# Two of the first six attention tiles turned by VectorE's block transpose and DMA moves instead of by TensorE

## The edit

Tiles 3 and 4 go the way that tiles 6 to 17 go: VectorE forms the reciprocals only, GpSimd multiplies the probabilities by them, VectorE transposes in blocks of 32 x 32, and eight DMA moves a tile put the blocks in place, all eight of tile 3 and four of tile 4 issued from SyncE, the other four of tile 4 from ScalarE. `attend_moved` leaves the two tiles' results in another order in PSUM, so ScalarE and VectorE take them out in two pieces each (`round_tokens`, `save_tokens`, `low_tokens`). V of the two tiles is laid out on the host accordingly. The order of TensorE's list changes in this stretch: the scores of tile 5 come earlier, inside unit 1, and into another bank; the products of tiles 3 and 4 with V come later, inside unit 3.

```diff
@@ -24,7 +24,8 @@
 RING = 10
 E = 4
 PH = 2 * E
-MOVES, TURNED_FROM = 8, TILES
+MOVES = 8
+MOVED = (3, 4) + tuple(range(TILES, 18))
 DM = 512
 
 
@@ -258,7 +259,20 @@
             return slot_p(t).rearrange("p (i h c) -> p h i c", i=2, h=HEADS)
 
         def moved_by(t):
-            return 16 * MOVES * (t - TURNED_FROM + 1)
+            return 16 * MOVES * (MOVED.index(t) // 2 + 1)
+
+        def turned_by(t):
+            return t + 1 - sum(m < t for m in MOVED)
+
+        def crossed_by(t):
+            return t + 1 if t < TILES else 2 * t - 4
+
+        def move_half(engine, t, b):
+            for i in range(2):
+                for j in range(2):
+                    to, at = BLK * b + 32 * j, BLK * b + 32 * i
+                    engine.dma_start(slot_p(t)[to:to + 32, 256 * i:256 * (i + 1)],
+                                     slot(t, 0)[at:at + 32, 256 * j:256 * (j + 1)]).then_inc(p_moved[t % 2], 16)
 
         def scored_by(w):
 
@@ -287,7 +301,7 @@
         kept_wo = nc.dram_tensor("kept_wo", [7, 3, P, 2, 2, 256], F32, kind="Internal").ap()
         kept_p = nc.dram_tensor("kept_p", [NT * E, P], F32, kind="Internal").ap()
         BA, BE, BC, BB = (0, 1), (2, 3), (4, 5), (6, 7)
-        UNIT_BANKS = ((0, 1), (2, 3), (0, 1), (6, 7), (0, 1), (6, 7), (4, 5), (6, 7))
+        UNIT_BANKS = ((0, 1), (2, 3), (0, 1), (6, 7), (2, 3), (6, 7), (4, 5), (6, 7))
 
         qk_in = [sem(f"qk_in{n}") for n in range(8)]
         v_in = [sem(f"v_in{n}") for n in range(8)]
...
@@ -438,13 +452,9 @@
                 sp.dma_start(slot(t, 2), v[t, :, :]).then_inc(v_in[qk_slot(t)], 16)
 
             def move_blocks(t):
-                sp.wait_ge(p_crossed, t - TURNED_FROM + 1)
+                sp.wait_ge(p_set, crossed_by(t))
                 for b in range(2):
-                    for i in range(2):
-                        for j in range(2):
-                            to, at = BLK * b + 32 * j, BLK * b + 32 * i
-                            sp.dma_start(slot_p(t)[to:to + 32, 256 * i:256 * (i + 1)],
-                                         slot(t, 0)[at:at + 32, 256 * j:256 * (j + 1)]).then_inc(p_moved, 16)
+                    move_half(sp, t, b)
 
             def load_a(j):
                 sp.dma_start(raw[:, j % 2, 0:1024], wab_in[j, :, 0:1024]).then_inc(raw_in[j % 2], 16)
@@ -530,6 +540,10 @@
                 for j in range(2, NPAIR):
                     sp.wait_ge(ab_lo, block_no(0, j - 1, 0))
                     load_ab(j)
+                    if j == 2:
+                        move_blocks(3)
+                        sp.wait_ge(p_set, crossed_by(4))
+                        move_half(sp, 4, 0)
                     if j > PLAIN:
                         for n in range(7):
                             store_block(0, j - 1, n)
...
@@ -689,7 +705,8 @@
                         load_w1s(w + 1, 2)
                     if T < NTH - 1 and w in (1, 3):
                         sp.wait_ge(scored, t + 1)
-                        sp.wait_ge(p_moved, moved_by(t))
+                        sp.wait_ge(p_moved[(t - 1) % 2], moved_by(t - 1))
+                        sp.wait_ge(p_moved[t % 2], moved_by(t))
                         load_qk(t + 1)
                         load_qk(t + 2)
                     sp.wait_ge(p3_made, 2 * Q + 2)
@@ -727,10 +744,15 @@
 
         @block.gpsimd
         def _(pool):
-            pool.memset(ident[:, :], 0.0).then_inc(ident_zero, 1)
-            pool.wait_ge(ident_zero, 1)
+            pool.memset(ident[:, :], 0.0).then_inc(pool_done, 1)
+            pool.wait_ge(pool_done, 1)
             pool.affine_select(out=ident[:, :], in_=ident[:, :], compare_op=ALU.not_equal, fill=1.0, base=0,
-                               pattern=[[-1, P]], channel_multiplier=1).then_inc(ident_set, 1)
+                               pattern=[[-1, P]], channel_multiplier=1).then_inc(pool_done, 1)
+            for t in (3, 4):
+                pr = slot_p(t).rearrange("p (h n) -> p h n", h=HEADS)
+                pool.wait_ge(rec_set, t + 1)
+                pool.tensor_tensor(pr, pr, rowrec[:, t % 2, :].unsqueeze(2).to_broadcast([P, HEADS, BLK]),
+                                   ALU.mult).then_inc(pool_done, 1)
 
         @block.tensor
         def _(pe):
@@ -757,7 +779,7 @@
 
             def attend(t, bank, column=0):
                 pe.wait_ge(v_in[qk_slot(t)], 16 * loads(t))
-                pe.wait_ge(pT_set, t + 1)
+                pe.wait_ge(pT_set, turned_by(t))
                 for m in range(2):
                     for b in range(2):
                         for u, r in ((0, 0), (1, 1), (0, 1), (1, 0)):
@@ -854,9 +876,9 @@
                     if p == 3:
                         pe.wait_ge(exp_done, TILES)
                     if p == 4:
-                        pe.wait_ge(pT_set, TILES)
+                        pe.wait_ge(xf_set, 4)
                     if p == 6:
-                        pe.wait_ge(xf_set, TILES - 1)
+                        pe.wait_ge(xf_set, TILES)
                     if p in (2, 3, 5, 6, 7):
                         pe.wait_ge(a_saved, p - 1)
                 for m in halves:
...
@@ -1253,7 +1277,7 @@
             pe.wait_ge(exp_done, 2)
             score(3, 4, 256)
             keep_warm_wide(1)
-            pe.wait_ge(ident_set, 1)
+            pe.wait_ge(pool_done, 2)
             turn_p(0, 0)
             keep_warm_wide(3)
             keep_warm(2)
@@ -1276,23 +1300,20 @@
             first_unit(0)
             first_unit(1)
             first_unit(2)
-            make_unit(1)
-            turn_p(3, 4)
-            make_unit(2, (0,))
-            pe.wait_ge(a_saved, 2)
-            pe.wait_ge(g_plain, 2)
-            pe.wait_ge(exp_done, 5)
-            score(5, 6)
-            attend(3, 2)
-            turn_p(4, 4)
-            make_unit(2, (1,))
+            make_unit(1, (0,))
+            pe.wait_ge(exp_done, 4)
+            score(5, 4)
+            make_unit(1, (1,))
+            make_unit(2)
             make_unit(3, (0,))
             pe.wait_ge(g_plain, 3)
             turn_p(5, 0)
+            pe.wait_ge(p_moved[1], moved_by(3))
+            attend_moved(3, 2, 0)
             make_unit(3, (1,), (0, 1))
-            attend(4, 4)
-            pe.wait_ge(xf_set, 4)
-            attend(5, 2)
+            pe.wait_ge(p_moved[0], moved_by(4))
+            attend_moved(4, 4, 0)
+            attend(5, 0)
             make_unit(3, (1,), (2, 3))
             for p in range(4, UNITS):
                 make_unit(p)
@@ -1330,18 +1351,35 @@
                 last.then_inc(exp_done, 1)
 
             def save_pT(t, bank):
-                act.wait_ge(p_turned, t + 1)
+                act.wait_ge(p_turned, turned_by(t))
                 if 2 <= t < TILES:
-                    act.wait_ge(attended, t - 1)
+                    act.wait_ge(attended, 3)
                 copy(slot_pT(t).rearrange("p n c -> p (n c)"), ps[:, bank, :]).then_inc(pT_set, 1)
 
             def features(bank, at=0):
                 return ps[:, bank:bank + 2, at:at + 256].rearrange("p u (m c) -> p u m c", m=2)
 
-            def round_x(t, bank):
+            def round_x(t, bank, column=0):
                 blk, at = (XA11 if t < 3 else XA21), t % 3 * P
                 act.wait_ge(attended, t + 1)
-                copy(x[:, blk:blk + 2, HI, :, at:at + P], features(bank)).then_inc(x_hi, 1)
+                copy(x[:, blk:blk + 2, HI, :, at:at + P], features(bank, column)).then_inc(x_hi, 1)
+
+            def tokens(bank, b):
+                return ps[:, bank + b, 0:256].rearrange("p (u m c) -> p u m c", u=2, m=2)
+
+            def round_tokens(t, bank):
+                act.wait_ge(attended, t + 1)
+                for b in range(2):
+                    at = t % 3 * P + b * BLK
+                    last = copy(x[:, XA21:XA21 + 2, HI, :, at:at + BLK], tokens(bank, b))
+                last.then_inc(x_hi, 1)
+
+            def save_tokens(t, bank):
+                act.wait_ge(x_lo, t + 1)
+                for b in range(2):
+                    at = t % 3 * P + b * BLK
+                    last = copy(xf(0)[:, 0:3:2, :, at:at + BLK], tokens(bank, b))
+                last.then_inc(xf_set, 1)
 
             def save_pT_half(m, bank):
                 turned = ps[:, bank, :].rearrange("p (r n c) -> p n r c", r=2, n=2)
@@ -1363,7 +1401,7 @@
                 if t % TILES < 3:
                     copy(xf(T)[:, (0 if T else 1):4:(3 if T else 2), :, at:at + P], features(bank, column)).then_inc(xf_set, 1)
                 elif T == 0:
-                    copy(xf(T)[:, 0:3:2, :, at:at + P], features(bank)).then_inc(xf_set, 1)
+                    copy(xf(T)[:, 0:3:2, :, at:at + P], features(bank, column)).then_inc(xf_set, 1)
                 else:
                     copy(xf_at(T, F21)[:, :, at:at + P], features(bank, column)[:, 0])
                     copy(xf_at(T, F22)[:, :, at:at + P], features(bank, column)[:, 1]).then_inc(xf_set, 1)
@@ -1861,21 +1899,21 @@
             round_ab(0, 1, 1)
             exp_heads(4, 6)
```

(67 more changed lines are left out.)

## What the kernel has to compute

```python
def _attn_ref(q, k, v):                      # q, k, v: 4 x 8 x 576 x 64
    scores = scale * np.matmul(q_c, k_c.transpose(0, 1, 2, 4, 3))   # in chunks of 64 tokens
    scores = scores - np.max(scores, axis=-1, keepdims=True)
    attn = np.exp(scores)
    attn = attn / (np.sum(attn, axis=-1, keepdims=True) + 1e-09)
    return np.matmul(attn, v_c)
...
def _moe_ref(x, w_a, w_b, w_out):            # 2304 x 512, F = 1536
    return (x @ w_a) * (x @ w_b) @ w_out
...
def _moe2_ref(x, domain_probs, w1, w2):      # 4 experts, F = 1024
    p = domain_probs / (domain_probs.sum(-1, keepdims=True) + 1e-09)
    for e in range(E):
        out += p[:, e:e + 1] * (np.maximum(x @ w1[e], 0.0) @ w2[e])
...
return _moe2_ref(x=_moe_ref(x=_attn_ref(q, k, v) as tokens x 512, ...), ...)
```

## Baseline

| what | value |
|---|---|
| median of three runs | 1158.18 us |
| the profiled execution: its time, its span | 1157.11 us, 1155.3 us |
| TensorE busy (matmuls) | 1150.5 us, 100% of the span |
| VectorE, ScalarE, GpSimd busy | 868.3, 489.7, 0.7 us |
| TensorE's granted clock | 1.0 |
| TensorE idle with a releaser, first 120 us | 2.3 us in all, the last of it before the matmuls at 16.02 us |
| start of tile 3's reciprocal on VectorE (0.20 us long) | 21.97 us |
| start of tile 4's exponentials on ScalarE, 1.82 us long | 22.25 us |
| start of tile 4's reciprocal on VectorE (0.20 us long) | 26.73 us |
| TensorE starts on turn 3, turn 4, turn 5 | 25.07, 28.81, 33.57 us |
| unit 4, the first to need tiles 3 to 5, starts | 37.45 us |

### Its profile

How to read it: one execution, slowest core, us unless ns; L and a number is a source line. 1 busy time by engine, 2 the same in 40 slices (tenths; PEclk the granted TensorE clock), 3 DMA queues, 4 the chain that set the end, 5 groups by cost and what they waited for, 6 DMA issues and landing times.

```text
span 1155.3 us, 18576 instructions
## 1 busy us (share of the span) xinstructions
PE 1150.5 (100%) x7475; PEld 1117.7 (97%) x7475; DVE 868.3 (75%) x1166; ACT 489.7 (42%) x830; POOL 0.7 (0%) x6
## 2 busy tenths in 40 slices
PE   9999999999999999999999999999999999999999
PEld 7999998889999999999999999999999999999999
DVE  7786889889788893367887878696346687777778
ACT  6554464444544542345434343334233533333334
POOL 0000000000000000000000000000000000000000
DMA  7396894979979989848777786857885867776762
GB/s 276 149 357 237 308 346 170 373 285 341 366 280 362 381 345 324 330 149 328 301 267 270 256 330 241 319 187 270 253 347 186 336 262 266 252 267 248 265 252 89
DMA packets 78201, 322.68 MB, mean 279 GB/s; under 512 B 8924, under 2 KB 19108, under 8 KB 61732
## 3 DMA queue, kind: packets, MB, share of 16 engines
q1 hardware_dynamic: 77396, 320.06, 75.1%
q10 hardware_dynamic: 720, 1.44, 0.3%
HBM read 221.81 MB, written 96.51 MB: 276 GB/s over the span
## 4 chain that ended last, share of the span: by engine, by line
PE 98%; DMA 1%; SPq 0%; issue 0%; DVE 0%
PE ps L738 22%; PE ps L739 22%; PE ps L740 22%; PE ps L1188 20%; PE ps L1099 11%; DMA late<-in_k 1%; PE ps L747 1%; PE ps L779 1%; PE ps L806 0%; SPq L431 0%; PE ps L878 0%; PE ps L755 0%; PE ps L766 0%; SPq L438 0%; SPq L450 0%
## 5 line engine op out<-in xcount | busy, mean ns | idle before, releaser
L1188 PE MATMUL ps<-hw,w2s 128*128 128x384 f32 x1320 | 231.4, 334 | 0.0
L1188 PEld LDWEIGHTS ps<-hw,w2s 128*128 128x128 f32 x1320 | 229.0, 188 | 0.0
L1317 ACT ACTIVATE ps<-ps 128x384 f32<-128x384 f32 (+1 forms) x185 | 92.1, 503 | 194.0 <-PE ps L740 184.1
L738 PE MATMUL ps<-x,wab 128*128 128x384 f32 x500 | 167.5, 335 | 0.0
L740 PE MATMUL ps<-x,wab 128*128 128x384 f32 x500 | 167.1, 334 | 0.0
L739 PE MATMUL ps<-x,wab 128*128 128x384 f32 x500 | 167.0, 334 | 0.0
L1317 ACT ACTIVATE hw<-xraw 128x768 fp32r<-128x768 f32 x112 | 94.6, 846 | 164.2 <-DVE xraw L2464 87.4
L738 PE MATMUL ps<-x,w1s 128*128 128x384 f32 x448 | 150.0, 335 | 0.0
L740 PE MATMUL ps<-x,w1s 128*128 128x384 f32 x448 | 149.6, 334 | 0.0
L739 PE MATMUL ps<-x,w1s 128*128 128x384 f32 x448 | 149.6, 334 | 0.0
L1099 PE MATMUL ps<-w,h 128*128 128x512 f32 x576 | 132.9, 391 | 0.0
(11 more groups left out here) (212 smaller groups left out, 1764.2 us busy)
## 6 DMA issues: line engine op xcount, KB each, us to landing
wab<-kept_ab SPq DMA_DIRECT2D x70, 512.0 KB, 5.5
w1s<-kept_w SPq DMA_DIRECT2D x32, 1024.0 KB, 6.7
w2s<-kept_w SPq DMA_DIRECT2D x16, 2048.0 KB, 7.6
w1s<-kept_w SPq DMA_DIRECT2D x16, 1536.0 KB, 6.2
w2s<-kept_w SPq DMA_DIRECT2D x16, 1536.0 KB, 6.5
kept_ab<-wab SPq DMA_DIRECT2D x42, 512.0 KB, 4.5
raw<-in_w SPq DMA_DIRECT2D x16, 1024.0 KB, 10.1
kept_w<-w SPq DMA_DIRECT2D x16, 1024.0 KB, 12.8
```

Of the source, the lines that this page charges most:

```text
L738: pe.matmul(dst, stat(HI), mov(HI), start=first, stop=False, skip_group_check=True)
L1188: return pe.matmul(ps[:, first_bank + s, 0:N], w2s[:, n, w_part, at:at + P], hw[:, H_PLACE[n], h_part, kt, :], start=begins, stop=ends, sk ...
L1317: return act.activation(dst, src, ACT.Copy)
```

## A guess before measuring

TensorE, busy for all but a few microseconds, was taken as the bound. Saving 0.9 us on two turns against 0.8 us of waits gave about 0.1 us gain: 1158.0 us, 1156.7 to 1159.8 in 8 of 10 cases.

## On the chip

Change in run time: +0.31%.

The changed kernel took 1162.03 us (median of six runs, 1158.60 to 1162.94) beside 1157.81 us for the kernel before: a ratio of 1.0031, 95% interval 1.002 to 1.0042, slower. The six runs lie far apart: 1158.60, 1160.13, 1162.02, 1162.05, 1162.73 and 1162.94 us, and the four above 1162 us had a mean granted TensorE clock of 0.997 to 0.999. The profiled execution is the quickest of them, 1158.60 us with a span of 1156.8 us.

A forecast was written before the change was run, and what follows sets the result against it.

The forecast's parts named there:

- what leaves TensorE's stream, and a new wait that stops it between 25 and 40 us: The only two things said to count on TensorE: 0.9 us saved by what leaves, 0.8 us taken for waits.
- Two turns at 0.45 us: On TensorE, one turn by identity leaves for each of tiles 3 and 4, about 0.45 us each, 0.9 us saved.
- 0.8 us of waits for moves and roundings: TensorE waiting for tiles 3 and 4, likely 0 to 1.9 us, with little room for ScalarE's rounding; taken as 0.8 us.
- the 1 to 2.5 us allowed: Time allowed for GpSimd's product of tile 3, which had no row; VectorE's took 0.69 us.
- The named way to a slower kernel: A move landing at 11.6 us with the next weights in flight: some 8 us of wait less 0.9, about 1165 us.

## Looking back

### Why the prediction was wrong

The forecast was no change, 1158.0 us (1156.7 to 1159.8): 0.9 us saved by two turns less, 0.8 us lost in waits for the moves. It became 1162.03 us beside 1157.81.

The main cause: TensorE runs out of instructions at one place 630 us behind the change, and stops there for 1.72 us in the profiled run. The two turns that were taken out, less a few semaphore instructions, move everything behind them 12 places ahead in TensorE's instruction stream. That stream comes in packets of 16 KB, about 258 instructions each (0.97 MB in 59 packets for some 15,230 instructions). At 670 us stand 128 small matmuls, the attends of two tiles and the scores of two more, which use 256 instructions in 2.0 us; before the change a packet went through between 666 and 669 us, ahead of them, and after it in the middle of them, between 671 and 673.4 us. TensorE stopped behind the 46th score matmul for 1.72 us, put down to "issue", with no semaphore to wait for. In all four traces with the stop, TensorE goes on 1.2 to 1.4 us after that packet's transfer has ended; in the four without it, the packet's transfer begins 1.5 to 3.0 us ahead of the group. The shift by itself is small: 12 instructions are six products ahead of the group, about 1.0 us at 0.17 us each. Against the start of the group the packet came 4.0 us later (2.9 us ahead of it before, 1.1 us behind it after). If it is asked for at the same place of the list, which no run shows, the other 3.0 us are a longer wait of the packet.

That this stop, and not the change's own work, is the loss is shown from both sides. With 12 instructions of warm-up added, the changed kernel took 1157.03 us beside 1157.60 (ratio 0.9993, interval 0.9984 to 1.0001) and had no stop. With 12 instructions of warm-up taken out, the kernel before took 1159.49 us beside 1157.60 (1.0024, interval 1.0014 to 1.0034) and stopped behind the very same score matmul.

Point by point:

- The forecast counted only what leaves TensorE's stream, and a new wait that stops it between 25 and 40 us. This is the step that failed. It looked for waits by semaphores near the change, and took TensorE's list elsewhere as untouched. The runs showed that a list shorter by 12 instructions, without the change, costs 1.9 us (1159.49 us beside 1157.60), of which about 0.4 us in its trace was a later start and the rest the same stop.
- Two turns at 0.45 us, 0.9 us saved. Too large as the net saving: from the first three-pass product of unit 1 to unit 4 the stretch shrank from 16.54 us (20.91 to 37.45) to 15.88 us (21.07 to 36.95), 0.66 us. 0.50 us of it was left at unit 4, the first products having started 0.16 us later, and it was still there at 670 us (669.93 against 670.43).
- 0.8 us of waits for moves and roundings. The profiled run had none, but by a narrow margin: in two other traces with the change in place tile 4's weight loads stood idle 0.39 and 0.43 us until its moves landed, against 0.25 us otherwise, so the term was 0 to 0.2 us. GpSimd's product took 1.04 us, near the lower end of the 1 to 2.5 us allowed; the transposes started at 23.82 and 27.66 us, and TensorE found the tiles of moved blocks in place at 32.83 and 34.70 us.
- The named way to a slower kernel, a move that lands after 11.6 us, did not happen: the moves of tiles 3 and 4 landed 1.8 to 2.3 us after their issue. The slower side came by another way.
- The size. In the profiled run the stop cost 2.0 us less 0.5 saved, 1.5 us. The median lost 4.2 us. The four runs above 1162 us had a mean clock of 0.997 to 0.999, and a run of 1162.26 us of the changed kernel with one load held back shows how: a stop of 2.38 us, then the clock at 0.50 (the 1.2 GHz level) between 678 and 680 us, about 1.5 us more (that run also lost 1.1 us to a wait near 303 us that no other trace has). Estimated from their mean clocks, (1 - 0.999 to 0.997) times 1160 us, the four runs lost 1.2 to 3.5 us by the clock. In the changed kernel itself such a run wasn't traced, so this last share is inferred. An idle of 2.65 us in another run left the clock at 1.00. The changed kernel measured a second time lost 1.7 us (1159.31 beside 1157.60, interval 1.0004 to 1.0022), with one run of ten at a mean clock under 1.000.

Why the packet is late: with only the 1.5 MB load of weights ahead of the scores held back, the stop stayed (2.38 us, 1161.44 us beside 1157.97). With the 2 MB load issued ahead of it held back too, the group ran through and the kernel took 1157.78 us beside 1157.57 (interval 0.9994 to 1.0013). So the stop needs at least one of these loads on the data queues: the 2 MB load is enough without the other, and whether the 1.5 MB load alone would do wasn't tried. Just how a packet is held up by them, and at which instruction it is asked for, stays open. The Trainium skill, in "Runtime: NRT & Kernel Launch", section "Instruction fetch mechanics", says that instructions come in 16 KiB blocks of 256 through a DMA queue of the sequencer's own, and that the cost of crossing a block is mostly hidden. The trace agrees with the size of a block (16 KB, 258 instructions by the count above); that it is hidden holds here for most blocks and not for this one, with 1.72 us in the open.

### What to carry to other kernels

Where a stretch of small matmuls uses instructions fast (here 256 in 2.02 us), and large loads are issued just ahead of it, an edit far away can make TensorE run dry there, merely by shifting the list. This is shown for a shift of 12 instructions and for this one place only. Look for an idle put down to "issue" in the middle of a row of like matmuls and for the instruction queue's packet beside it, and before an edit is judged by a few tenths of a per cent, run it and the kernel before with the same number of instructions ahead (a few warm-up matmuls do). Here that turned a change measured as 0.31% slower into one that can't be told from the kernel before, 0.9993 (interval 0.9984 to 1.0001).

### What the runs showed that was not expected

- The stop is not of one length: 0.94, 1.72, 2.38 and 2.65 us in four traces, always behind the 46th of the 64 score matmuls.
- TensorE's start differs from trace to trace by as much as the change saves: three of the first warm-up matmuls, the same in all kernels, took 0.96 us in one trace and 1.49 us in another. The 0.5 us saved can't be told from that in a few runs.
- GpSimd multiplied 128x512 f32 by a broadcast operand in 1.04 us where VectorE takes 0.69 us.
